# Weight sums of a middle layer made early by GpSimd and kept in DRAM

**Trace summary.** The page is one execution under the profiler, slowest core; times in us unless marked ns, Lnnn a source line. Parts: engine busy times, 40 slices in busy tenths (PEclk is TensorE's granted clock), DMA queues, the critical chain, the costliest instruction groups (busy, mean ns, idle before and its releaser), DMA issues. The chain is left out here.

```text
span 1048.9 us, 19167 instructions
## 1 busy us (share of the span) xinstructions
PE 1023.4 (98%) x6054; PEld 951.5 (91%) x6054; DVE 628.9 (60%) x1325; ACT 599.6 (57%) x1342; POOL 526.8 (50%) x502
## 2 busy tenths in 40 slices
PE   7999999998999999999989999999999999999998
PEld 5888888887999999999989999999999988888886
DVE  6888888888986455444988786755322342222221
ACT  5888888897655344443566656666554742323331
POOL 7777878888577675865932330372441830000000
PEclk9999999999899999999989999999999999999999
DMA  6322332220213434445547757324534554344442
GB/s 174 72 53 55 69 70 47 59 48 1 71 54 130 146 127 147 155 143 196 182 153 220 224 169 204 115 106 161 176 131 162 187 177 127 98 128 128 127 124 65
DMA packets 146982, 130.55 MB, mean 124 GB/s; under 512 B 68961, under 2 KB 142433, under 8 KB 146785
## 3 DMA queue, kind: packets, MB, share of 16 engines
q1 hardware_dynamic: 140128, 121.55, 38.3%
q10 hardware_dynamic: 6784, 8.13, 2.3%
HBM read 80.88 MB, written 48.76 MB: 124 GB/s over the span
## 5 line engine op out<-in xcount | busy, mean ns | idle before, releaser
L675 PE MATMUL psum<-xop,wop 128*128 128x384 f32 x840 | 282.4, 336 | 2.4 <-ACT u L1603 1.1
L676 PE MATMUL psum<-xop,wop 128*128 128x384 f32 x840 | 281.6, 335 | 0.0
L677 PE MATMUL psum<-xop,wop 128*128 128x384 f32 x840 | 281.6, 335 | 0.0
L675 PEld LDWEIGHTS psum<-xop,wop 128*128 128x128 f32 x840 | 158.5, 189 | 4.2 <-issue 2.0
L676 PEld LDWEIGHTS psum<-xop,wop 128*128 128x128 f32 x840 | 158.5, 189 | 0.0
L677 PEld LDWEIGHTS psum<-xop,wop 128*128 128x128 f32 x840 | 158.4, 189 | 0.0
L1172 DVE TENSOR_TENSOR hh<-hs,hh 128x384 fp32r<-128x384 f32 x96 | 57.3, 600 | 140.3 <-ACT hh L1568 140.3
L1824 POOL TENSOR_TENSOR wop<-wst,wop 128x512 fp32r<-128x512 f32 x60 | 84.9, 1431 | 85.1 <-ACT wop L1454 85.1
L1568 ACT CAST hh<-hs 128x384 fp32r<-128x384 f32 x96 | 49.1, 513 | 124.9 <-PE psum L677 119.8
L675 PE MATMUL psum<-wo,hh 128*128 128x512 f32 x288 | 112.1, 389 | 0.8 <-DVE hh L1172 0.8
L676 PE MATMUL psum<-wo,hh 128*128 128x512 f32 x288 | 112.1, 389 | 0.0
(11 more groups left out here) (165 smaller groups left out, 2230.1 us busy)
## 6 DMA issues: line engine op xcount, KB each, us to landing
hid<-v_ring SPq DMA_DIRECT2D x216, 192.0 KB, 2.0
hs<-hid SPq DMA_DIRECT2D x180, 192.0 KB, 2.4
hs_more<-hid SPq DMA_DIRECT2D x42, 192.0 KB, 2.7
wst<-in_moe_w_in_dram SPq DMA_DIRECT2D x20, 256.0 KB, 3.7
out_dram<-yo ACTq DMA_DIRECT2D x18, 256.0 KB, 3.1
q_in<-in_q_dram SPq DMA_DIRECT2D x32, 128.0 KB, 2.4
v_in<-in_v_dram SPq DMA_DIRECT2D x32, 128.0 KB, 2.3
wo_raw<-in_moe_w_out_dram SPq DMA_DIRECT2D x16, 256.0 KB, 3.3
```

What stands on the lines that cost most here:

```text
L675: nc.tensor.matmul(dst, ah, bh, start=start, stop=False, skip_group_check=True)
L676: nc.tensor.matmul(dst, ah, bl, start=False, stop=False, skip_group_check=True)
L677: return nc.tensor.matmul(dst, al, bh, start=False, stop=stop, skip_group_check=True)
```

**Timings so far.**

- median of three, us: 1050.94 (1049.71 to 1052.09)
- profiled execution: time, span, us: 1050.93, 1048.9
- TensorE (PE) busy: 1023.4 us, 98%
- VectorE (DVE) busy: 628.9 us, 60%
- ScalarE (ACT) busy: 599.6 us, 57%
- GpSimd (POOL) busy: 526.8 us, 50%
- granted clock of TensorE, mean: 0.993

**Computes.**

```python
# attention, B=4 H=8 S=576 D=64: causal softmax part and a memory part, mixed by a gate
local = softmax(causal(q @ k.T / 8)) @ v
mem_out = (phi(q) @ M_prev) / (phi(q) . z_prev + 1e-6)
x = (g * mem_out + (1 - g) * local)        # as 2304 tokens x 512
# first layer, d_ff 1536
gate = x @ moe_w_gate                      # w_gate
h = gate * sigmoid(gate) * (x @ moe_w_val) # w_val
x = h @ moe_w_out                          # w_mid, 1536 x 512: the first layer's second weights
# second layer, d_ff 2048
h = x @ moe2_w_in                          # w_in
out = (h * sigmoid(1.702 * h)) @ moe2_w_out
```

**Change tried.** POOL makes the four sums in two halves of the weights (c = 0 in units 5 to 9, c = 1 in units 14 to 16) in three buffers that lie over free scratch. SP loads the blocks for it, stores the sums to a new DRAM tensor, and in units 15 and 16 loads all seven weights complete, so that nothing adds them there any more. The low parts of step 0 move from unit 17 to unit 16, those of step 1 from the end of unit 17 into it, and those of steps 2 to 6 by one operand. The loads of the next unit weights in unit 14 come sooner, and POOL's sums of x for e = 3 get three waits on the second product's progress.

```diff
+    w2_sums = nc.dram_tensor("w2_sums", [4, P, 2, PAIRS1 // 2, 2 * P], F32, kind="Internal").ap()
+        code = [at(f"code{b}", (183296, 186368, 208384)[b], [P, PAIRS1 // 2, 2 * P])
+                for b in range(3)]
+        CODE_IN = ((0, 1), (1, 1), (0, 0), (1, 0))
+        CODE_IN_AT = (0, 1, 2, 0)
+        CODE_OUT_AT = (1, 0, 2, 1)
+        CODED = {1: 0, 4: 1, 2: 2, 6: 3}
+        w_mid_v = w_mid.rearrange("(i t p) n -> t p i n", t=2, p=P)
 # SP
+            def load_code(c, k):
+                if k == 0:
+                    if c == 0:
+                        sp.wait_ge(x_lo, 3 * OPS)
+                    else:
+                        sp.wait_ge(code_stored, 16 * 4)
+                elif k == 3:
+                    sp.wait_ge(code_stored, 16 * (4 * c + 3))
+                t, half = CODE_IN[k]
+                sp.dma_start(code[CODE_IN_AT[k]][:],
+                             w_mid_v[t][:, c * PAIRS1 // 2:(c + 1) * PAIRS1 // 2,
+                                        2 * P * half:2 * P * (half + 1)]).then_inc(code_in, 16)
+
+            def store_code(c, k):
+                sp.wait_ge(code_made, 4 * c + k + 1)
+                sp.dma_start(w2_sums[k][:, c], code[CODE_OUT_AT[k]][:]).then_inc(code_stored, 16)
+
+            def load_w2(st):
+                if st == 0:
+                    sp.wait_ge(mm_done, 14 * 15)
+                if st in CODED:
+                    sp.wait_ge(code_stored, 16 * (8 if st == 6 else 7))
+                    src = w2_sums[CODED[st]].rearrange("p c i n -> p (c i) n")
+                else:
+                    t, half = {0: (0, 0), 3: (1, 0), 5: (1, 1)}[st]
+                    src = w_mid_v[t][:, :, 2 * P * half:2 * P * (half + 1)]
+                sp.dma_start(w2[st][:], src).then_inc(w2_in[st], 16)
-                    if n == FIRST_OF[w] and 2 <= n < N1 - 1 and k >= 5:
+                    if n == FIRST_OF[w] and 2 <= n < 14 and k >= 5:
+                    if n == 14 and k in (2, 5):
+                        load_w(w + 1, 0 if k == 2 else 2)
+                        load_w(w + 1, 1 if k == 2 else 3)
+                    if n in (6, 14) and k >= 4:
+                        store_code(n // 14, k - 4)
+                    if n in (7, 15) and k == 0:
+                        load_code(n // 15, 3)
+                    if n == 15 and k:
+                        load_w2(k - 1)
+                    if n in (9, 16) and k == 0:
+                        store_code(n // 16, 3)
+                    if n == 16 and k == 4:
+                        load_w2(OPS - 1)
+                if n in (4, 12):
+                    for k in range(3):
+                        load_code(n // 12, k)
 # DVE
-            def w2_sum_op(s, c):
...
-                        if g == 0 and st < 5 and i in (0, 2):
+                        if g == 0 and st < 5 and i in (1, 3):
                             w2_lo_op(st + 2, i // 2)
-                if n == N1 - 2 and k in (2, 3, 4, 5):
-                    w2_sum_op((k - 2) // 2, k % 2)
+                if n == N1 - 2 and k in (5, 6):
+                    w2_lo_op(0, k - 5)
                 if n == N1 - 1:
                     if k in (1, 2):
-                        w2_lo_op(0, k - 1)
+                        w2_lo_op(1, k - 1)
...
                     hh_lo1_op(HH1 - 1)
-                    w2_lo_op(1, 0)
-                    w2_lo_op(1, 1)
 # ACT
-            def load_w2():
...
-                if n == N1 - 3 and k == 0:
-                    load_w2()
-                if n == N1 - 2 and k in (5, 6):
-                    w2_hi_op(0, k - 5)
+                if n == N1 - 2 and k in (3, 5):
+                    w2_hi_op(0, k // 4)
 # POOL
+                if e == 3:
+                    pool.wait_ge(op_done, 2 * OPS * PAIRS1)
                 nc.gpsimd.tensor_tensor(pieces(t_1), x_half(half + 1, 0), x_half(half, 0),
...
+                if e == 3:
+                    pool.wait_ge(op_done, 2 * OPS * PAIRS1 + PAIRS1)
                 nc.gpsimd.tensor_tensor(pieces(t_2), x_half(half + 1, 1), pieces(t_1),
...
+                if e == 3:
+                    pool.wait_ge(op_done, 2 * OPS * PAIRS1 + 2 * PAIRS1)
                 nc.gpsimd.tensor_tensor(pieces(t_3), x_half(half + 1, 1), x_half(half + 1, 0),
-            def w2_sum_op(s, c):
...
+            def code_sums(c):
+                pool.wait_ge(code_in, 16 * (4 * c + 3))
+                a21, a22, a11 = code[0][:], code[1][:], code[2][:]
+                nc.gpsimd.tensor_tensor(a22, a21, a22, ALU.add).then_inc(code_made, 1)
+                nc.gpsimd.tensor_tensor(a21, a11, a21, ALU.subtract).then_inc(code_made, 1)
+                pool.wait_ge(code_made, 4 * c + 1)
+                nc.gpsimd.tensor_tensor(a11, a22, a11, ALU.subtract).then_inc(code_made, 1)
+
+            def code_last(c):
+                pool.wait_ge(code_in, 16 * (4 * c + 4))
+                pool.wait_ge(code_stored, 16 * (4 * c + 3))
+                nc.gpsimd.tensor_tensor(code[1][:], code[0][:], code[2][:], ALU.subtract
+                                        ).then_inc(code_made, 1)
-                if w == NJ1:
-                    w2_sum_op(0, 0)
-                    w2_sum_op(0, 1)
+                if w in (4, 6):
+                    code_last(w // 6)
                 w_lo_op(w, 0)
...
+                if w in (3, 6):
+                    code_sums(w // 6)
                 if w in (4, 5):
                     late_sums(w - 4)
                 encode_beside(w, LAST_OF[w - 1] - 1)
             t2_sums(N1 - 2)
-            w2_sum_op(1, 0)
-            w2_sum_op(1, 1)
             pool.wait_ge(op_done, 4 * PAIRS1)
```

More of the change, by code:

```diff
@@ L245, in build @@
         hid_stored = [sem(f"hid_stored{i}") for i in range(8)]
-        w2_in = {st: sem(f"w2_in{st}") for st in (0, 3, 4, 5)}
-        w2_sum = sem("w2_sum")
-        w2_sum_pool = sem("w2_sum_pool")
+        w2_in = [sem(f"w2_in{st}") for st in range(OPS)]
+        code_in = sem("code_in")
+        code_made = sem("code_made")
+        code_stored = sem("code_stored")
         w2_hi = sem("w2_hi")
@@ L1186, in w2_lo_op @@
                     dve.wait_ge(late_stored, 16 * 4 * T_LATE)
[L1187 to L1190, removed]
                 nc.vector.tensor_tensor(w2_l[st][:, chunk(c)], w2[st][:, chunk(c)],
@@ L1526, in w2_hi_op @@
             def w2_hi_op(st, c):
[L1528 to L1533, removed]
+                act.wait_ge(w2_in[st], 16)
                 if st == 0:
```

**After the run.** Change in run time: -0.58%.

The changed kernel takes 1044.25 us (1042.83 to 1045.98), against 1050.94 before, both medians of five executions: a ratio of 0.9942 with a 95% interval of 0.9928 to 0.9955. The profiled execution took 1044.25 us, with a span of 1042.4 us.

The account below looks back on a forecast made before the run. The prediction took TensorE, busy for 98% of the span, as the bound. Gains of 5.5, 1.0 and 0.5 us less 0.2 for late stores made 6.8 us net: 1044.1 us, range 1042.0 to 1047.5.

Parts of the forecast that it names:

- Start of the second products: Four low parts of w2 on VectorE, 3.55 us, precede hidden tiles TensorE needs; breaking up that block gives back 5.5 us.
- The clock: At the second products' start, granted clock averages 0.72 after TensorE's 2.62 us wait; with the 3.55 us block gone, no fall.
- ACT's issues: Four load issues take ACT 6.25 us and delay its copies, costing TensorE 1.1 us; moving them gives back 1.0 us.
- Late stores: Hidden stores issued by SP land late and take 0.2 us away from the gain.
- the rival that the prediction named, SP and its late stores: SP waits in units 9 and 15, stores land late, TensorE idles some 4 us in each, clock falls: 1055 us; slower 0.05.
- Sums of x: POOL's back-to-back sums hold VectorE up and TensorE waits 0.78 us at 627 us; 0.5 us comes back.

**Why the time was predicted right, and the reason only in part.**

The forecast was 1044.1 us, and 1044.25 was measured. Its sum was 5.5 us at the start of the second products, 1.0 us at ACT's load issues and 0.5 us at the sums of x, less 0.2 us for hidden stores that land late.

**The main cause.** Most of the gain comes from taking the eight sums of w2 off VectorE and POOL in units 15 to 17. With nothing but those sums and the waits for them left out of the kernel before (loads, issues and order untouched), it went from 1050.69 to 1046.58 us, 4.1 of the 6.7 us that the change brought. In the kernel before, VectorE is busy for 28.51 of the 30 us ahead of and into the second products, POOL for 23.70; in the changed kernel it is 24.45 and 16.65. With that room the fifth hidden tile comes in time, and the wait of 0.95 us ahead of the long one is gone. The trace shows one piece of this directly: beside POOL's last two sums VectorE needed 1.63 and 1.27 us for two operations that took 0.56 and 0.55 us without them. What the four sums on VectorE and the four on POOL are worth by themselves was not tested, nor were the earlier loads of unit weights in unit 14.

**Start of the second products, 5.5 us: right in size, wrong in its reason.** The second product went from 139.40 to 132.84 us; without the 0.78 us at the sums of x that is 5.8 us. The prediction gave this to the four low parts of w2 that stood in a row, 3.55 us, ahead of the sixth hidden tile. The step that failed is this reason: the order of VectorE's work was not by itself what cost the time.

- With the block put back (3.56 us, and a wait of 2.2 us behind it) and the sums still gone, the changed kernel took 1045.74 us, most of the gain.
- With the block broken up and the sums left where they were, the kernel took 1049.95 us, no clear gain over 1050.61. The second product got 4.6 us shorter, but the low parts that moved into units 16 and 17 met a full VectorE, and TensorE waited 1.39 and 0.68 us in unit 17.
- On top of the room, the order is worth 1.3 us by the medians without the sums (1046.58 to 1045.25 us), and in the changed kernel 1.5 us by the medians and nothing by the ratios. The intervals overlap in both cases, so its worth is not clear of noise. Only the shorter wait in the traces is plain.

The order alone left a wait of 0.89 us for the sixth tile, the room alone one of 2.23 us; together they bring it down to 0.47 us.

**The clock.** That the clock would not fall was right. It is a large part of the sum: in the kernel before, the granted clock averaged 0.72 over 12 us behind waits of 0.95 and 2.62 us, and 33 matmuls were made where the changed kernel makes 67. The waits themselves shrank by 3.1 us (0.95 and 2.62 to 0.47), so of the 5.8 us some 2.7 are the clock's, by estimate. After a single wait of 2.2 us the clock fell in one execution (0.86, 48 matmuls, the changed kernel with the block put back) and stayed full in another (1.00, 56 matmuls, the kernel before without the sums). So stalls of the same length came at two prices; how much of the scatter between executions this makes was not measured.

**ACT's issues, 1.0 us: won and given back.** In unit 15 TensorE makes 25 matmuls in the 4 us in which it made 17. But the 18 units of the first layer took 267.28 us before and 267.34 after. Nor is 1.1 us a fixed price: in three other kernels that issue these loads from ACT the issues took 5.43 to 6.53 us, and TensorE waited 0.30 to 1.40 us.

**Late stores, 0.2 us: mis-sized, 1.2 us in the profiled execution.** Six loads of 768 KB in unit 15 fill the DMA engines (a share of 1.04, 404 GB/s from 500 to 510 us). A hidden store issued behind them at 506.51 us lands 7.7 us later, against a median of 2.0 us for these stores. VectorE stands for 2.08 and 2.45 us waiting for such stores, and TensorE for 0.39 and 0.79 us. It is the rival that the prediction named, SP and its late stores, at a small part of the size it gave it (4 us a wait, and a fallen clock), and the stores were late behind the loads on the queue, where the prediction had SP itself waiting. "DMA: Bandwidth & Descriptors" of the Trainium skill (Queues, rings and completion order) says that each DMA engine takes a queue's descriptors in ring order; a store that lands 7.7 us after its issue, behind loads of its own queue, agrees with that.

The stores alone do not explain the 0.79 us. In the changed kernel with the block of low parts put back, VectorE waited 2.24 and 2.83 us for stores, but TensorE only once, for 0.54 us. What that kernel lacks there is the two low parts that the change moves to unit 16 on VectorE, right behind the late store (1.34 and 2.04 us). So this wait seems to need both, a late store and the moved low parts. How much of the 1.2 us falls in a usual run stays open, for in an execution with the same loads and low parts (and without the three waits in the sums of x) VectorE waited 0.95 us for a store and TensorE not at all there.

**Sums of x, 0.5 us: 0.78.** The prediction counted on most of a wait that it put to POOL's back-to-back sums of x. With the three new waits in these sums taken out of the changed kernel, TensorE's wait of 0.78 us came back whole, in the one execution that was made.

The terms as read from the two profiled executions are 5.8 + 0.78 + 1.1 for the issues, less 1.2 for the stores: 6.5 us, the difference of the two spans (the first two add up to the second product's 6.56 us by the way they were taken). That the forecast came within 0.2 us is in part luck: all four terms were too small, the three gains by 0.7 us together and the loss at the stores by 1.0, and the errors nearly cancelled.

**What to carry to other kernels.**

- Before a block of work is moved ahead of a critical point, look at how full its engine is where it is to go. With VectorE busy for 28.5 of 30 us, a better order brought waits of 1.39 and 0.68 us some 15 us earlier, and no clear gain.
- Sums of constants can be made where an engine has holes and fetched complete; the price is traffic, 8.7 MB here. Bulk loads on the queue of small stores that an engine waits for can delay those stores (7.7 us to landing here, against a median of 2.0), so look for that engine's waits on them.
- Split the gain by the first matmul of each stage. Here that told at once that the second product held all of it, and that the first layer had given back what it won.

**What the runs showed of the hardware.**

Beside POOL's work, an operation of VectorE on two SBUF tiles can take two to three times as long. In the kernel before with its low parts moved as in the change, a low part of w2 (128x768) took 0.95 us with POOL idle (the last row) and 2.04 us beside POOL; but another one, also beside POOL, took 0.94 us:

```profile
515.47 2.04 DVE L1191 TENSOR_TENSOR w2l<-w,w2h 128x768 fp32r<-128x768 f32 x1
...
520.97 0.55 DVE L1284 TENSOR_TENSOR g_ring<-psum,u 128x384 f32<-128x384 f32 x1
...
526.98 0.94 DVE L1191 TENSOR_TENSOR w2l<-w,w2h 128x768 fp32r<-128x768 f32 x1
...
541.91 0.95 DVE L1191 TENSOR_TENSOR w2l<-w,w2h 128x768 fp32r<-128x768 f32 x1
```

Over the eight traces, low parts that VectorE made singly from 505 to 546 us took 0.94 to 2.05 us while POOL was busy, and 0.94 or 0.95 us while it was idle. So a busy POOL is not enough by itself; what decides was not tested. Operations with one input in PSUM, as in the second row, took 0.54 to 0.56 us either way.

So the four sums that left POOL also gave VectorE time, as at POOL's last two sums in the kernel before (1.63 and 1.27 us for 0.56 and 0.55, on tiles of 128x384). The "GPSIMD Engine Reference" of the Trainium skill (Specifications) says that GpSimd shares its SBUF interfaces with VectorE, with contention for instructions that have two SBUF inputs; the traces agree, with factors from one to about three.
